# A gated dynamic convolution with a two-layer MLP: lanes outermost in a group's token order, first loads split over two queues, weight loads and conversions reordered

## The edit

The blocks that a transpose writes are put in another order: within the 128 tokens of one accumulator the lane is now outermost (r) and the four tokens of a lane innermost (j), where before the four were outermost and the lanes innermost. So the transposes write with a stride of 4 elements, and the store's pattern in `out` has 32 rows outermost instead of 4. The first group's loads of `weight_gen` and `x` are issued half by SyncE and half by ScalarE, `weight_gen` first. The weight loads come in another order, all by SyncE. The conversions `in_high(4)` and `in_high(5)` move from ahead of the tiles to behind tiles 2 and 3; later ones move too. For the first group, `turn_main` comes ahead of `rest_low`.

```diff
--- before.py
+++ after.py
@@ -25,7 +25,8 @@
               8: ("in", 6), 9: ("in", 7), 10: ("out", 3)}
 
 
-HIGHS_AFTER = {1: ("out", 1), 3: ("in", 6), 4: ("in", 7), 5: ("out", 2), 7: ("out", 3)}
+HIGHS_AFTER = {1: ("out", 1), 2: ("in", 4), 3: ("in", 5), 5: ("out", 2), 6: ("in", 6), 7: ("in", 7),
+               9: ("out", 3)}
 
 WARM_PRODUCTS, WARM_FROM = 10, 8
 W_CHUNKS = 4
@@ -69,7 +70,7 @@
     w_quads = (weight_gen.rearrange("b s h k -> (b s h k)").rearrange("(r t e) -> r t e", r=LANES, e=H * K)
                .rearrange("r t (q e) -> q r t e", q=QUADS))
     out_steps = (out.rearrange("t d -> (t d)").rearrange("(r f) -> r f", r=LANES)
-                 .rearrange("r (g j e) -> j r g e", j=STEP // TOK, e=TOK * D))
+                 .rearrange("r (g j e) -> r j g e", j=STEP // TOK, e=TOK * D))
     w_in_quads = w_in.rearrange("(q c) f -> q c f", q=QUADS)
     w_out_tiles = w_out.rearrange("(n p) d -> p n d", p=P)
 
@@ -275,24 +276,27 @@
                 sp.dma_start(out_raw[:, c * CT:(c + 1) * CT, :], w_out_tiles[:, c * CT:(c + 1) * CT, :]
                              ).then_inc(out_w_loaded[c], 16)
 
-            for q in range(QUADS):
+            for q in range(QUADS // 2):
                 load_gen(sp, 0, 0, q)
+            for q in range(QUADS // 2):
+                load_x(sp, 0, 0, q)
             load_main(sp, 0)
-            load_rest(sp, 1, 0)
-            load_out(0)
+            for half in range(2):
+                load_rest(sp, half, 0)
             load_main(sp, 1)
             for half in range(2):
                 load_rest(sp, half, 1)
+            load_out(0)
             for q in range(QUADS):
                 load_gen(sp, 0, 1, q)
             for q in range(QUADS):
                 load_x(sp, 0, 1, q)
+            load_out(1)
             load_main(sp, 2)
             for half in range(2):
                 load_rest(sp, half, 2)
-            load_out(1)
+            load_out(2)
             load_main(sp, 3)
-            load_out(2)
             load_out(3)
 
             def reload(pair, b):
@@ -474,9 +478,10 @@
                     nc.scalar.activation(out_cross[:, i, :], acc[i][:, D:2 * D], ACT.Copy
                                          ).then_inc(cross_copied, 1)
 
-            for q in range(QUADS):
+            for q in range(QUADS // 2, QUADS):
+                load_gen(act, 0, 0, q)
+            for q in range(QUADS // 2, QUADS):
                 load_x(act, 0, 0, q)
-            load_rest(act, 0, 0)
             exponent(0, 0)
 
             def in_high(half):
@@ -504,8 +509,6 @@
             act.wait_ge(rest_turned, 1)
             nc.scalar.activation(xt_rest[0][:], rest_turn[:], ACT.Copy).then_inc(first_xt_rest_done, 1)
             exponent(0, 1)
-            in_high(4)
-            in_high(5)
 
             def body(pair):
                 for b in range(2):
@@ -579,11 +582,14 @@
             def by_block(t):
                 return t.rearrange("p (j i) c -> p i j c", i=TOK)
 
+            def lanes_first(t):
+                return t[:].rearrange("p (i r j) -> p i j r", i=TOK, r=LANES)
+
             def turn_main(pair, b):
                 wait_conv(dve, pair, b)
                 if not (b == 0 and is_first(pair)):
                     wait_xt_low(dve, *before(pair, b))
-                nc.vector.transpose(main_turn[:], by_block(conv[b][:])[:, :, :, 0:MAIN]
+                nc.vector.transpose(lanes_first(main_turn), by_block(conv[b][:])[:, :, :, 0:MAIN]
                                     ).then_inc(main_turned, 1)
 
             def turn_rest(pair, b):
@@ -593,7 +599,7 @@
                 elif not is_first(pair):
                     wait(dve, xt_rest_copied, pair, 32, 16 * (b - 1))
                 wait(dve, hidden_done, pair, 2 * NT, NT * (b - 1))
-                nc.vector.transpose(rest_turn[:], by_block(rest_parts[:].bitcast(F32))
+                nc.vector.transpose(lanes_first(rest_turn), by_block(rest_parts[:].bitcast(F32))
                                     ).then_inc(rest_turned, 1)
 
             def sum_outputs(pair, b):
@@ -624,9 +630,9 @@
             for step in range(1, 7):
                 softmax(0, 0, step)
             convolve(dve, nc.vector, 0, 0)
+            turn_main(0, 0)
             dve.wait_ge(rest_high_done, 1)
             rest_low(nc.vector, 0).then_inc(first_rest_low_done, 1)
-            turn_main(0, 0)
             turn_rest(0, 0)
             dve.wait_ge(xt_high_done, 1)
             main_low(nc.vector, 0).then_inc(first_xt_low_done, 1)
```

## What the kernel has to compute

```python
# x: (4, 4096, 192), weight_gen: (4, 4096, 8, 7); K = 7 taps, 8 heads of 24 channels
w = exp(weight_gen - max(weight_gen, axis=-1))
w = w / (sum(w, axis=-1) + 1e-09)
x_pad = concatenate([zeros(B, 6, D), x], axis=1)          # causal
x_unf = x_pad[:, idx, :].reshape(B, S, K, H, group)       # idx = s + k
y = einsum('bshk,bskhg->bshg', w, x_unf).reshape(16384, 192)
# w_in: (192, 2048), w_out: (2048, 192)
h = y @ w_in
g = where(h >= 1, h, where(h <= -1, 0.0, (h + 1)**2 / 4))
out = g @ w_out                                           # (16384, 192) float32
```

## The kernel as it stood

| | before |
|---|---|
| median of 3 runs | 1222.12 us (1222.02 to 1222.13) |
| the profiled execution's own time | 1222.06 us |
| its span | 1220.2 us |
| PE busy | 1185.1 us (97%) |
| DVE busy | 841.3 us (69%) |
| ACT busy | 901.4 us (74%) |
| POOL busy | 731.9 us (60%) |
| chain that ended last | PE 93%, DVE 2%, SPq 2%, ACT 1%, DMA 1% |
| first product of the first group starts | 22.73 us |
| last addition into `out_sb` ends | 1211.30 us |

### Profiler output for the unedited kernel

How to read it: one execution, slowest core, us unless ns; L and a number is a source line. 1 busy time by engine, 2 the same in 40 slices (tenths; PEclk the granted TensorE clock), 3 DMA queues, 4 the chain that set the end, 5 groups by cost and what they waited for, 6 DMA issues and landing times.

```text
span 1220.2 us, 21278 instructions
## 1 busy us (share of the span) xinstructions
PE 1185.1 (97%) x6676; PEld 1066.4 (87%) x6676; DVE 841.3 (69%) x1436; ACT 901.4 (74%) x1774; POOL 731.9 (60%) x473
## 2 busy tenths in 40 slices
PE   3899999999999999999999999999999999999996
PEld 2789999999998999899899899989998998999896
DVE  6977667776667776677776677776667766677654
ACT  2777777777777777777777777777777777777774
POOL 1787775556775557775557775557765557765300
PEclk9999999999999999999999999999999999999999
DMA  8112222012221112221112221112221112220000
GB/s 150 36 31 44 44 44 43 18 25 43 43 43 38 21 27 43 43 43 36 22 29 43 43 43 29 27 30 43 43 43 26 29 31 43 43 43 21 12 24 13
DMA packets 171875, 45.59 MB, mean 37 GB/s; under 512 B 160848, under 2 KB 162896, under 8 KB 171856
## 3 DMA queue, kind: packets, MB, share of 16 engines
q1 hardware_dynamic: 168848, 44.68, 18.5%
q10 hardware_dynamic: 3008, 0.67, 0.4%
HBM read 24.62 MB, written 12.58 MB: 30 GB/s over the span
## 4 chain that ended last, share of the span: by engine, by line
PE 93%; DVE 2%; SPq 2%; ACT 1%; DMA 1%; issue 0%; DVEq 0%
PE slot L689 48%; PE acc L709 46%; DVE slot L569 1%; SPq L253 1%; DMA in_rest<-in_moe_w_in 1%; DVE gate_low L575 1%; SPq L233 1%; ACT gate_high L451 0%; DVE out_parts L620 0%; SPq L240 0%; DMA xt_rest<-rest_turn 0%; SPq L246 0%; ACT square L446 0%; DVE gen_sum_eps L552 0%; DVE gen_shift L546 0%
## 5 line engine op out<-in xcount | busy, mean ns | idle before, releaser
L709 PE MATMUL acc<-out_parts,gate_high 128*128 128x384 f32 x2048 | 613.4, 356 | 5.8 <-DVE gate_low L575 5.8
L575 DVE TENSOR_TENSOR gate_low<-slot,gate_high 128x512 fp32r<-128x512 f32 x512 | 352.4, 688 | 352.7 <-ACT gate_high L451 352.2
L709 PE MATMUL acc<-out_parts,gate_low 128*128 128x192 f32 x2048 | 513.5, 251 | 0.5 <-DVE gate_low L575 0.5
L440 ACT ACTIVATE half_relu<-slot 128x512 f32<-128x512 f32 x512 | 307.3, 600 | 249.5 <-PE slot L689 246.5
L709 PEld LDWEIGHTS acc<-out_parts,gate_high 128*128 128x128 f32 x2048 | 384.6, 188 | 37.5 <-DVE gate_low L575 8.7
L709 PEld LDWEIGHTS acc<-out_parts,gate_low 128*128 128x128 f32 x2048 | 390.0, 190 | 18.9 <-DVE gate_low L575 0.7
L569 DVE SCALAR_TENSOR_TENSOR slot<-slot,square 128x512 f32<-128x512 f32 x512 | 352.7, 689 | 4.0 <-ACT square L446 4.0
L451 ACT ACTIVATE gate_high<-slot 128x512 fp32r<-128x512 f32 x512 | 304.6, 595 | 30.8 <-DVE slot L569 28.0
L446 ACT ACTIVATE square<-half_relu 128x512 f32<-128x512 f32 x512 | 324.4, 634 | 0.0
L352 POOL TENSOR_TENSOR tap<-x_in,tap_w 128x768 f32<-128x768 f32 x186 | 288.8, 1560 | 0.0
L371 POOL TENSOR_TENSOR conv<-conv,tap 128x768 f32<-128x768 f32 x124 | 231.9, 1870 | 0.0
(11 more groups left out here) (42 smaller groups left out, 554.1 us busy)
## 6 DMA issues: line engine op xcount, KB each, us to landing
x_in<-in_x SPq DMA_DIRECT2D x120, 132.0 KB, 3.1
out<-out_sb SPq DMA_DIRECT2D x32, 384.0 KB
xt_rest<-rest_turn SPq DMA_DIRECT2D x31, 256.0 KB, 2.4
gen_in<-in_weight_gen SPq DMA_DIRECT2D x128, 28.0 KB, 4.5
out_raw<-in_moe_w_out SPq DMA_DIRECT2D x4, 384.0 KB, 9.7
in_main<-in_moe_w_in SPq DMA_DIRECT2D x4, 256.0 KB
x_in<-in_x ACTq DMA_DIRECT2D x4, 132.0 KB
in_rest<-in_moe_w_in SPq DMA_DIRECT2D x8, 64.0 KB, 5.4
```

The lines of the kernel that those rows point to most:

```text
L440: nc.scalar.activation(half_relu[n % 2][:], tile_slot(n)[:], ACT.Relu, scale=0.5, bias=0.5).then_inc(relu_done, 1)
L575: nc.vector.tensor_tensor(gate_low[n % 4][:], tile_slot(n)[:], gate_high[n % 4][:].bitcast(F32), ALU.subtract).then_inc(gate_low_done, 1)
L709: ins = nc.tensor.matmul(dst, stationary, moving, start=(n == 0 and j == 0), stop=(n == NT - 1 and j == 1))
```

## On the chip

New time over old: 0.9927, so faster.

| | before | after |
|---|---|---|
| median | 1222.07 us (1221.97 to 1222.13, 4 runs) | 1213.11 us (1212.96 to 1213.42, 4 runs) |
| ratio | | 0.9927, 95% interval 0.991 to 0.9944 |
| span of the profiled execution | 1220.2 us | 1211.4 us |
| first product of the first group starts | 22.73 us | 20.66 us |
| first gate (DVE SCALAR_TENSOR_TENSOR) starts | 31.52 us | 25.86 us |

The span lost 8.8 us: 5.7 us behind the last sum and 3.1 us ahead of the landing of the second group's copy. Between those two points nothing changed: 1211.30 - 67.60 = 1143.7 us before and 1208.22 - 64.56 = 1143.7 us after.

What follows compares the result with a forecast made beforehand. TensorE was taken to bound the kernel between its edges, so gains lie at start and end: store 5.2, conversions 3.5 and first loads 1.0 us sum to 9.7 us, giving 1212.4 us, range 1208.5 to 1217.0.

Steps and rivals of the forecast that it cites:

- The steady part: Between the kernel's edges: TensorE bounds it, 2.29 us a tile, 1172 us for 512 tiles; the change leaves its products alone.
- The store: Behind the last sums: with 32 rows outermost the last store spreads over 16 engines, 3.6 us instead of 8.9, gain 5.2.
- The start: First 67 us: gates start earlier through moved conversions, 3.5 us, and the first convolution through earlier generator weights, 1.0 us.
- First loads: At the start: generator weights first on both queues let gen_max start before 6.63 us, advancing the first convolution about 1 us.
- Conversions moved behind tiles 2 and 3: At the start: moving two ScalarE conversions into the loop starts the gates about 4 us earlier, counted as 3.5 us.
- Strided transposes: Strongest way to a slower kernel: 62 transposes at 1.4 instead of 0.7 us could add 21.7 us; should mostly hide.
- w_out's chunks: Smaller risk at the start: out_w's first chunk arrives later and holds up the first group's conversions; no size given.

## Afterwards

### Why the prediction was right

The kernel took 1213.11 us where 1212.4 were forecast, with a range of 1208.5 to 1217.0. The main cause of the gain, 5.7 of the span's 8.8 us, is the last store: its pattern in `out` has 32 rows outermost instead of 4, and from the last sum into `out_sb` to the end of the span it took 3.2 us instead of 8.9, with a share of the 16 DMA engines of 0.57 instead of 0.26. The other 3.1 us come from a first group that starts earlier.

**The steady part does not move.** The forecast said that TensorE bounds it and that nothing in it changes. From the landing of the second group's copy (`xt_rest`, which TensorE needs for that group) to the last sum it took 1143.7 us before and after. Transposes of 1.09 in place of 0.70 us, two in each group, hide behind TensorE; with the new token order alone these 1143.7 us were the same too.

**The store: forecast 5.2 us, measured 5.7.** It was read from DMA's share of 0.21 to 0.26 in the last stretch, a quarter of 16 engines, and priced by the copy of 256 KB that lands in 2.4 us (3.6 us for the store in place of 8.9, which is 5.3 and not 5.2 us). The gap behind the last sum fell from 8.9 to 3.2 us. With the store cut into four DMAs of 32 rows, in the old token order, it was 3.7 us at a share of 0.85; cut into two DMAs of two rows, 11.5 us at 0.13. That settles that the outermost row count is the cause.

**The start: forecast 4.5 us, measured 3.1.** It is a sum of terms of which two were mis-sized, one was left out and one was called a small risk:

- First loads: forecast 1.0 us. The first softmax started 2.3 us earlier, at 4.34 in place of 6.63 us, and with the split taken back the kernel took 1215.19 us, 2.1 us longer. The step that failed was "the loads share one DMA budget, so no more": the engines were indeed full (a share of 0.97 to 1.52 from 2 to 6 us before), but `weight_gen` alone went first, and the x that had stood beside it was not needed until 7.25 us.
- Conversions moved behind tiles 2 and 3: the first gate (VectorE's first step of the piecewise activation) came 4 us earlier, as forecast (27.56 in place of 31.52 us with this part alone). But 3.5 us were counted, and 2.2 came out of it in seven runs of ten (a median of 1219.91 us) and nothing in three.
- Strided transposes: only the loop was looked at. The first group's two stand ahead of everything; with the token order alone the last sum ended 1.1 us later than before. This was in no term of the sum.
- w_out's chunks: the forecast saw the later first chunk as a risk. The order of the other chunks mattered, and it helped: with the old order the kernel took 1215.39 us, since ScalarE waited 3.57 us for w_out's second chunk behind tile 1.

The total, 9.7 us forecast and 9.0 measured, is nearer than its parts, and that is luck: the end was put 0.5 us too low and the start 1.4 us too high, and within the start the errors had both signs.

**Why gains and losses at the start do not add up.** In the first group VectorE's softmax steps, and its subtractions that form the low parts of the weights, meet GpSimd's convolution of the second group. Each that meets a GpSimd operation does its work only when that one is over: an addition on 32 elements took 1.71 us instead of 0.18. What such operations take beyond their plain durations is called over-length here; it was 5.7 us before and 4.7 us after.

The first gate came 5.7 us earlier, and 2.6 us of that were gone when the second group's copy landed. The new wait of 3.12 us for the third group's `weight_gen`, less the 1.0 us of over-length saved, makes 2.1 of them; two longer transposes lie there as well. So the wait looked like the place where the gain had gone. But loading that `weight_gen` earlier removed the wait and gained 0.5 us, since the over-length grew from 4.7 to 8.1 us; undoing the split of the first loads shortened the wait by 2.6 us and raised the over-length by 2.7. With most of GpSimd's convolution of the second group left out the over-length fell to 1.2 us and the kernel to 1210.06 us, and there the earlier load gave its 2.7 us, 1207.36 us. So the idle time was paid for by fewer collisions: beside GpSimd the load is worth 0.5 us and GpSimd's convolution 3.1, and the load pays in full only when GpSimd is out of the way.

A second thing can take back a gain at the start. With the third group's softmax moved three tiles later the wait was gone too and the copy landed 2.0 us earlier, but in the profiled execution TensorE's granted clock then fell from 2.4 to 1.2 GHz for 3.4 us, 1.5 us behind a pause of 1.79 us, and the part to the last sum grew from 1143.7 to 1145.3 us. Of 2.0 us 0.4 were left in it.

What stays open: why some versions have two levels 2.2 us apart. With everything changed but the token order the kernel ran at 1217.5 or 1219.8 us. A profile of the lower level has a wait of 2.77 us and 5.0 us of over-length. One of the same kernel with its store cut into four DMAs, 2.2 to 2.6 us slower than its fastest runs, has 3.54 and 6.4, together 2.2 us more; one with the store cut into two, also of the upper level, has 3.32 and 6.7. The granted clock fell alike in all three ahead of the second group, so it is not that. That the arrival of one load, 0.3 to 0.8 us earlier or later, decides how the later operations meet fits these profiles, but no run was made for it.

### What to carry to other kernels

Behind the last compute instruction look at the share of the 16 DMA engines: about 0.25 for a large transfer is four engines' worth, and a pattern with 32 rows outermost on the DRAM side instead of 4 took 5.7 us off a 384 KB store. Cutting the DMA along its short outer dimension did nearly the same (3.7 against 3.2 us from the last sum to the end) without another layout. A wait at the start is worth what its removal changes in the run, not its length: ask what the other engine does meanwhile. When small VectorE operations take as long as GpSimd's large ones in the timeline, count what they take beyond their plain durations before any wait. When a gain at the start does not reach the end, look at the granted clock behind it as well.

### What the hardware showed that was not expected

- A 128x512 transpose in 32x32 blocks takes 0.70 us with contiguous writes and 1.09 us when it writes every fourth float32 (1.08 to 1.11 us in its 32 executions).
- Two DMAs of two outermost rows each, issued 0.56 us apart, together kept a share of 0.13, two engines of 16: the second added none.
- A 32-element VectorE addition took 1.71 us beside a GpSimd operation of 1.83 us. VectorE's gates and gate lows, which read PSUM, kept 0.68 to 0.69 us in the same stretch.
- With the later softmax TensorE's granted clock fell to 1.2 GHz for 3.4 us at 64.1 us, 1.5 us behind a pause of 1.79 us, and this cost 1.6 us.
